# A fused attention and mixture-of-experts kernel: two heads' tails share one block of 128 rows

**Profiler page.** How to read it: one execution, slowest core, us unless ns; L and a number is a source line. 1 busy time by engine, 2 the same in 40 slices (tenths; PEclk the granted TensorE clock), 3 DMA queues, 4 the chain that set the end, 5 groups by cost and what they waited for, 6 DMA issues and landing times.

```text
span 906.9 us, 17566 instructions
## 1 busy us (share of the span) xinstructions
PE 861.1 (95%) x5202; PEld 769.7 (85%) x5203; DVE 435.1 (48%) x926; ACT 366.7 (40%) x700; POOL 262.9 (29%) x259
## 2 busy tenths in 40 slices
PE   4999999999927999999999999989999999999997
PEld 3989898989826888888888888789999999999995
DVE  6677777777689466283879000045131312213020
ACT  4666766676753343344343344334121212112111
POOL 3333333322445555454656443221010000000000
PEclk9999999999967999999999999999999999999999
DMA  6544555557447463463665311144010010000001
GB/s 173 157 118 125 136 139 143 148 138 200 135 133 249 152 203 116 142 220 101 222 211 174 120 36 35 59 119 137 35 35 24 24 36 24 1 36 1 35 1 35
DMA packets 51136, 98.10 MB, mean 108 GB/s; under 512 B 24024, under 2 KB 24024, under 8 KB 51104
## 3 DMA queue, kind: packets, MB, share of 16 engines
q1 hardware_dynamic: 44064, 79.83, 30.3%
q0 software_dynamic: 3440, 11.27, 4.2%
q10 hardware_dynamic: 3600, 6.56, 1.9%
HBM read 79.67 MB, written 17.97 MB: 108 GB/s over the span
## 4 chain that ended last, share of the span: by engine, by line
PE 91%; DVE 3%; DMA 2%; issue 1%; ACT 1%; SPq 1%; POOL 0%; DVEq 0%; ACTq 0%
PE m_psH L1308 15%; PE m_psY L1308 15%; PE psO L752 9%; PE o_psU L1556 8%; PE o_psU L1558 8%; PE o_psU L1557 8%; PE psT L737 5%; PE psS L718 4%; PE psS L719 3%; PE o_psD L1556 3%; PE o_psD L1558 3%; PE o_psD L1557 3%; PE m_psT L1335 2%; PE psT L762 2%; DMA kl<-cum_dram 1%
## 5 line engine op out<-in xcount | busy, mean ns | idle before, releaser
L752 PE MATMUL psO<-v_sb,pT 128*128 128x73 f32 (+1 forms) x960 | 117.1, 258 | 0.0
L624 ACT ACTIVATE prob<-negs,rowmin 128x128 f32<-128x128 f32 (+4 forms) x160 | 94.7, 598 | 46.5 <-DVE rowmin L504 46.5
L752 PEld LDWEIGHTS psO<-v_sb,pT 128*128 128x128 f32 (+1 forms) x960 | 104.5, 174 | 8.9 <-issue 5.2
L1308 PE MATMUL m_psH<-wexp,m_x_high 128*128 x400 | 103.4, 401 | 1.0 <-ACT m_x_high L1245 1.0
L1308 PE MATMUL m_psY<-wexp,m_h_high 128*128 x400 | 97.5, 396 | 1.2 <-ACT m_h_high L1256 1.2
L1556 PE MATMUL o_psU<-x_high,wb_high 128*128 128x384 f32 x288 | 97.5, 338 | 0.0
L1558 PE MATMUL o_psU<-x_high,wb_low 128*128 128x384 f32 x288 | 96.3, 334 | 0.0
L1557 PE MATMUL o_psU<-x_low,wb_high 128*128 128x384 f32 x288 | 96.2, 334 | 0.0
L1205 POOL TENSOR_TENSOR m_h_low<-hT,m_h_high 128x512 fp32r<-128x512 f32 x48 | 75.2, 1586 | 70.6 <-ACT hT L1257 70.6
L847 DVE TENSOR_TENSOR wexp<-raw,wexp 128x1024 fp32r<-128x1024 f32 x60 | 93.4, 1561 | 1.9
L504 DVE CUSTOM_DVE_ANT_0 negs<-psS,later 128x128 f32<-128x128 f32 (+4 forms) x160 | 83.8, 539 | 13.4 <-PE psS L719 9.1
(11 more groups left out here) (179 smaller groups left out, 1608.6 us busy)
## 6 DMA issues: line engine op xcount, KB each, us to landing
raw<-in_w SPq DMA_DIRECT2D x64, 512.0 KB, 4.9
qk_raw<-in_qk SPq DMA_DIRECT2D x64, 288.0 KB, 4.2
ys_dram<-y ACTq DMA_DIRECT2D x25, 256.0 KB, 2.0
vT_sb<-in_vT SPq DMA_DIRECT2D x16, 288.0 KB, 3.0
raw<-in_wf SPq DMA_DIRECT2D x6, 768.0 KB, 5.0
v_sb<-in_v SPq DMA_DIRECT2D x32, 128.0 KB, 2.5
x_dram<-xall SPq DMA_DIRECT2D x16, 256.0 KB, 3.5
out_rows_dram<-out_rows SPq DMA_DIRECT2D x16, 256.0 KB, 2.0
```

What stands on the lines that cost most here:

```text
L624: nc.scalar.activation(prob[u][:, 0:keys_of[u]], negs[u][:, :], ACT.Exp, bias=rowmin[u][:, :], scale=-1.0).then_inc(exp_done, 1)
L752: last = nc.tensor.matmul(psO[0:m, p, u * W:(u + 1) * W], pT[u][:, j * m:(j + 1) * m], v_sb[:, p, j, :], start=(j == 0), stop=(j == u))
L1308: return nc.tensor.matmul(out, rows[:, c, :], cols, start=start, stop=stop)
```

**Timings so far.**

| | before |
|---|---|
| time, median of 3 (lowest to highest) | 909.71 us (908.56 to 911.03) |
| the profiled execution: its own time, its span | 908.83 us, 906.9 us |
| busy over the span | PE 95%, PEld 85%, DVE 48%, ACT 40%, POOL 29% |
| of 45 to 91 us (attention) | PE 46.00 us, DVE 34.13, ACT 29.82, POOL 14.03 |
| of 136 to 181 us (attention) | PE 44.91 of 45.00 us, DVE 33.31, ACT 31.21, POOL 14.31 |
| of 250 to 272 us (routing) | PE 6.05 of 22.00 us, DVE 19.81, ACT 12.65, POOL 10.33 |

**Computes.**

```python
def attn(q, k, v, f):                       # (B, H, S, D), f is (B, H, S)
    cum = np.cumsum(np.log(np.clip(f, 1e-4, 1)), axis=-1)
    s = q @ k.T / sqrt(D) + cum[:, :, :, None] - cum[:, :, None, :]   # causal mask
    return softmax(s) @ v
def moe(x):                                 # one expert a token, by cosine similarity
    logits = normed(x) @ normed(expert_emb).T / tau
    e, gate = argmax(logits), softmax(logits)[argmax]
    return gate * (relu(x @ w1[e]) @ w2[e])            # w1 512x1024, w2 1024x512
def moe2(x):
    return max(x @ u1, x @ u2, x @ u3) @ u_out          # u 512x768, u_out 768x512
out = moe2(moe(attn(q, k, v, f).transpose(0, 2, 1, 3).reshape(2304, 512)))
```

**Modification.** Heads are taken in pairs, the same head of two neighbouring batches. A pair has nine steps: four full blocks of the first head, one block (step T) with the 64-row tails of both, four full blocks of the second. The q of the second head is stored with its tail ahead and zeros around, so that one accumulation over both heads gives the scores of both tails; one set of transposes and one set of value products, with the values of both heads side by side (146 columns), serves both. Row minimum, exponentials and copies go by these nine steps. The waits of all engines are counted anew. Tokens now fill 18 blocks, and routing works on 18 instead of 20; the two small DMAs that moved tails are gone. `x` is stored in ten DMAs: the first two batches as three whole groups of blocks, the other two by column parts.

The core of the diff (added lines alone; what they replace stands in the kernel above):

```diff
...
+    d.NC = d.N // P
+    assert d.N % P == 0 and d.NH == 4 * d.HB
+    d.x_stores = 10
...
+    by_act = (0, 1, 2, 3, T, T + 2, T + 4)
+    by_dve = (T + 1, T + 3)
+    assert NB == 5 and S == 4 * P + TAIL and HB % 2 == 0 and sorted(by_act + by_dve) == list(range(STEPS))
+    def columns(i):
+        return i if i < T else i - T - 1
...
+        def store_blocks(eng, first, last, low, high):
+            eng.dma_start(d.x_dram[first * P:last * P, low:high].rearrange("(n p) m -> p n m", p=P),
+                          d.xall[:, first:last, low:high]).then_inc(d.x_stored, 16)
...
+            def pair(i, r, qk=True, vT=True):
+                sp.wait_ge(scores_done, i * STEPS + (T + 1))
+                load_cum(sp, i * 2 + 2, 0)
+                if qk:
+                    next_qk(i + 2, 0)
+                if vT:
+                    next_vT(i + 3, (r + 1) % 2)
+                sp.wait_ge(scores_done, i * STEPS + STEPS)
+                load_cum(sp, i * 2 + 3, 1)
+                sp.wait_ge(pv_done, i * STEPS + (T + 1))
+                load_v(sp, i * 2 + 2, 0)
+                if qk:
+                    next_qk(i + 2, 1)
+                sp.wait_ge(pv_done, i * STEPS + STEPS)
+                load_v(sp, i * 2 + 3, 1)
...
+            with sp.Fori(0, NP // 4) as i:
+                for r in range(2):
+                    pair(i * 2 + r, r)
+            half = NP // 2
+            for i in range(half, NP - 1):
+                if i < half + 3:
+                    sp.wait_ge(x_done, NP)
+                    store_blocks(sp, 3 * (i - half), 3 * (i - half) + 3, 0, DM)
+                if i == half + 4:
+                    sp.wait_ge(x_done, 2 * (half + 4))
+                    for n in range(3):
+                        store_blocks(sp, BS + 3 * n, BS + 3 * n + 3, 0, DM // 2)
+                if i == half + 6:
+                    sp.wait_ge(x_done, 2 * (half + 6))
+                    store_blocks(sp, BS, 2 * BS, DM // 2, DM * 3 // 4)
+                if i >= half + 5:
+                    for n in range(2):
+                        load_expert(sp, d, 0, 0, 2 * (i - half - 5) + n)
+                pair(i, i % 2, qk=i + 2 < NP, vT=i + 3 < NP)
+            for n in range(3):
+                store_blocks(sp, BS + 3 * n, BS + 3 * n + 3, DM * 3 // 4, DM)
...
+            def pair(i):
+                for p in range(2):
+                    pool.wait_ge(q_ready, i * 2 + (p + 1))
+                    split_k(i * 2 + p, p)
+                    copy_q(i * 2 + p, p)
...
+                scale_sums(i, p, n)
+                o = slots(psO[:, p, 0:n * W])
+                blocks = ds(s * BS + p * FULL, FULL)
+                nc.vector.tensor_tensor(d.xall[:, blocks, ds(h * D, D)], o[:, first:n, 0:D],
+                                        rsum[:, p, first:n].unsqueeze(2).to_broadcast([P, FULL, D]), ALU.mult)
+                if p == 1:
+                    for a in range(2):
+                        rows = slice(a * TAIL, (a + 1) * TAIL)
+                        nc.vector.tensor_scalar(d.xall[rows, ds(s * BS + 2 * FULL, 1), ds(h * D, D)
+                                                       ].rearrange("p a c -> p (a c)"), o[rows, a, 0:D],
+                                                rsum[rows, 1, a:a + 1], None, ALU.mult)
+                        nc.vector.tensor_scalar(d.parts[rows, ds(s * BS + 2 * FULL, 1), ds(h, 1), :
+                                                        ].rearrange("p a b e -> p (a b e)"), o[rows, a, D:D + E],
+                                                rsum[rows, 1, a:a + 1], None, ALU.mult)
+                nc.vector.tensor_tensor(d.parts[:, blocks, ds(h, 1), :].rearrange("p n a e -> p n (a e)"),
+                                        o[:, first:n, D:D + E],
+                                        rsum[:, p, first:n].unsqueeze(2).to_broadcast([P, FULL, E]), ALU.mult
+                                        ).then_inc(x_done, 1)
...
+            def pair(i, r, first=False, last=False):
+                for n in range(STEPS):
+                    if n + 2 < STEPS:
+                        row_min(i, r, n + 2)
+                        row_min(i + 1, 1 - r, n + 2 - STEPS)
+                    if n in by_dve:
+                        copy(i, r, n)
+                    if n == 2 and not first:
...
+                        exponentials(i + 1, 0)
+                    if n in by_act:
...
+            pair(NP - 1, 1, last=True, squares=True)
+            square(BS - 1, BS)
+            for n in range(BS, 2 * BS):
...
+            def prepared(i, p):
+                pe.wait_ge(q_ready, i * 2 + (p + 1))
+                pe.wait_ge(k_ready, i * 2 + (p + 1))
+                pe.wait_ge(qa_ready, i * 2 + (p + 1))
+                pe.wait_ge(cum_loaded[p], i * 16 + 16)
+            def scores(i, r, n):
+                at, p = score_bank(r, n), head_of(n)
+                if n == 0:
+                    prepared(i, 0)
+                if n == T:
+                    prepared(i, 1)
+                back = 4 if n < T or n == STEPS - 1 else 3
+                if not (isinstance(i, int) and i * STEPS + n < 4):
+                    pe.wait_ge(rowmin_done, i * STEPS + (n + 1 - back))
+                if n == T:
...
+                            nc.tensor.matmul(psS[:, at + bank, 0:S // 2], qs[:, a, q_tail[a]], kh[:, a, cols],
+                                             start=(a == 0), stop=False)
+                            last = nc.tensor.matmul(psS[:, at + bank, 0:S // 2], qa[:, a, q_tail[a]], kl[:, a, cols],
+                                                    start=False, stop=(a == 1))
...
+                if n == T:
+                    turns = [(j * P, j) for j in range(FULL)]
+                elif n == T + 1:
+                    nc.tensor.transpose(psT[:, bank, 0:P], prob[T][:, FULL * P:NB * P], d.ident[:, :])
+                    turns = [(P, 0)]
+                else:
+                    turns = [(j * P, j) for j in range(b + 1)]
+                for at, j in turns:
...
+                    copied(i, n + 1)
+                if n in (0, T):
+                    pe.wait_ge(v_loaded[p], i * 32 + 32)
+                    pe.wait_ge(ven_copied, i * 2 + (p + 1))
+                    if not (isinstance(i, int) and i == 0):
+                        pe.wait_ge(x_done, i * 2 + (p - 1))
+                if n == T:
+                    for j in range(NB):
+                        last = nc.tensor.matmul(slots(psO[:, 1, 0:2 * W]), pT[T][:, j * P:(j + 1) * P],
+                                                v_sb[:, :, j, :], start=(j == 0), stop=(j == NB - 1))
+                else:
+                    at = (b + 2 * p) * W
...
+            def pair(i, r, first=False, last=False):
+                for n in range(STEPS):
+                    if n + 3 < STEPS:
+                        scores(i, r, n + 3)
...
+    def heads(a):
+        return np.ascontiguousarray(np.swapaxes(a.reshape(B // 2, 2, H, *a.shape[2:]), 1, 2)).reshape(B * H, *a.shape[2:])
+    def tails_ahead(a):
+        return np.stack([a[0::2], np.roll(a[1::2], TAIL, axis=1)], axis=1).reshape(a.shape)
...
```

More of the change, by code:

```diff
@@ L195, in attention, with head_of, used_last @@
     W = D + E + 1
[L197 to L203, removed]
+    NP = NH // 2
+    FULL = NB - 1
+    T = FULL
+    STEPS = 2 * FULL + 1
+    BS = STEPS
+    by_act = (0, 1, 2, 3, T, T + 2, T + 4)
[3 more added lines that the diff above has]
+        return i if i < T else i - T - 1
+    def head_of(i):
+        return int(i > T)
+    def used_last(i):
+        return STEPS if i == T else (FULL + 1 if i > T else FULL)
     s_scan = sem("a_chain")
@@ L243, in attention @@
         later = sb("later", [P, NB * P])
[L244 to L248, removed]
+        tail_later = sb("tail_later", [P, S])
+        keys_of = [(u + 1) * P for u in range(FULL)] + [S]
+        negs = [sb(f"negs{u}", [P, keys_of[u]]) for u in range(NB)]
+        rowmin = [sb(f"rowmin{u}", [P, 1]) for u in range(NB)]
+        prob = [sb(f"prob{u}", [P, (u + 1) * P]) for u in range(NB)]
+        pT_tail = sb("pT_tail", [P, NB * P + P])
+        pT = [pT_tail[:, NB * P:NB * P + P]] + [sb(f"pT{u}", [P, (u + 1) * P])[:, :] for u in range(1, FULL)
+                                                ] + [pT_tail[:, 0:NB * P]]
+        rsum = sb("rsum", [P, 2, FULL + 2])
         logf = sb("logf", [NH, S])
@@ L347, in next_cum @@
[L347 to L354, removed]
-            clear_places()
[L356 to L376, removed]
+            def next_qk(i, p):
+                sp.wait_ge(q_ready, i * 2 + (p - 1))
+                sp.wait_ge(k_ready, i * 2 + (p - 1))
+                load_qk(sp, i * 2 + p, p)
@@ L411, in copy_q, with ven_copy @@
                 hold(pool, pool_passed)
[L412 to L418, removed]
+                nc.gpsimd.tensor_copy(qa[0:D, p, q_at[p]], qs[0:D, p, q_at[p]].bitcast(F32)).then_inc(qa_ready, 1)
+            def ven_copy(i, p):
+                pool.wait_ge(ven_kept, i + 1)
```

(276 more changed lines are left out.)

307 lines of the change are left out of this document (120 added, 187 removed).

**Effect.** Change in run time: +1.8%.

The kernel after takes 926.69 us (median of 4, 924.07 to 928.22) against 910.12 us before: the ratio is 1.0181, with a 95% interval of 1.0153 to 1.0209. It is slower by 16.6 us. In the profiled execution the span grew by 15.3 us (906.9 to 922.2).

A forecast was written before the change was run, and what follows sets the result against it. TensorE was taken to bound attention. From 909.7 us, 10 us were saved (9 over the pairs, 1 in routing) and 5 given back (3 in preparation, 2 at the start): about 905 us, between 892 and 917.

The forecast's parts named there:

- TensorE's work a pair falls by 0.6 us: Attention, tail work of a pair: shared transposes and value products save 0.6 us, or 9 us over 16 pairs.
- The preparation of the second head gives back 0.2 us a pair: Attention, low q and k due at the next pair's step 1: 0.2 us a pair lost, 3 us in all.
- strongest counter-case: Attention: preparation chain or decay rows set every pair's period, 0.5 us or more above the old, 918 us; slower overall 0.26.
- The waits for decay rows, 13.2 us before, stay about the same: Attention, loads queued behind q, k and stores: the waits move, but their 13.2 us sum is little changed.
- 2 us more at the start: Start of the kernel: two extra preparations cost 2 us more.
- 1 us less in routing: Routing, on 18 blocks: may give 1 us more of saving.

**Why the prediction was wrong.**

The prediction said 905 us (892 to 917), faster; the kernel took 926.69 us, 1.8% more than before. **The main cause is a wait: GpSimd makes the low half of the second head's k only after VectorE has made the low half of its q, and the new order of steps leaves too little time for that chain before TensorE needs the result.** With GpSimd's wait for the low q taken out, and nothing else changed, the kernel took 904.74 us, 22 us less. A second, smaller cause is the order in which SyncE issues transfers near the end: with the bulk transfers moved behind the decay rows alone, the kernel took 920.56 us, 6.1 us less.

- *TensorE's work a pair falls by 0.6 us.* Right in kind, too small. With both waits out a pair takes 13.58 us, against 14.69 us before in pairs without a wait, 1.11 us less. The shared block accounts for 0.75 us (2.97 against 3.72 us). Most of the other 0.36 us lies in TensorE's instructions next to the tails: before, the low scores of 384 columns ahead of a tail's transposes took 0.27 us from start to start and the two transposes ahead of its value products 0.31 us, and the same instructions take 0.18 and mostly 0.22 to 0.25 us in the kernel with both waits out, twice a pair. Why they are shorter no run tested.
- *The preparation of the second head gives back 0.2 us a pair.* This is the step that failed: the cost of this wait was about 1.7 us a pair (15.37 us in the kernel after, 13.65 us with the wait out). The place was right (low q at VectorE's step 7, then 1.42 us for the low k and a copy, all due at step 1 of the next pair). The sum of the chain was too short, because VectorE takes its work in order and makes the low q only after it has copied TensorE's transposes of step 7. One turn of the kernel after shows it:

```profile
138.77 0.49 PE L805 MATMUL psT<-ident,prob 128*128 128x128 f32 x3
139.29 0.56 DVE L577 COPY pT<-psT 128x384 f32<-128x384 f32 x1 [0.69 <-PE psT L805]
139.88 0.76 DVE L514 SCALAR_TENSOR_TENSOR qs<-qk_raw,qs 64x576 fp32r<-64x576 f32 x1
140.72 1.43 POOL L425 TENSOR_TENSOR kl<-qk_raw,kh 64x576 fp32r<-64x576 f32 x1 [1.65 <-DVE qs L514]
142.11 0.65 POOL L432 CAST qa<-qs 64x576 fp32r<-64x576 f32 x1
```

  From these transposes to the next shared block, which began at 143.09 us, the chain took 4.32 us; TensorE had work for 3.16 us of it, until 141.93 us, and stood still for the rest. The chain closes to a loop, because TensorE comes to these transposes only after the shared block before: 10.92 us from that block's start at 127.85 us, and 4.32 us more, are the 15.24 us of this pair. So work that TensorE saves after step 7's transposes only lengthens its wait. Before, the copy of q ended at 129.29 us and the scores that use it began at 132.29 us, 3.0 us to spare, so the same wait cost nothing there:

```profile
128.64 0.65 POOL L412 CAST qa<-qs 64x576 fp32r<-64x576 f32 x1
...
132.29 0.38 PE L718 MATMUL psS<-kh,qs 128*128 128x256 f32 x1
```

  The loss of about 1.7 us is more than the 1.17 us of the largest gap, since shorter waits of 0.2 to 0.46 us went with it when the wait was taken out. The prediction's strongest counter-case, that this chain sets the period of every pair at 0.5 us or more above the old one, is what happened in the middle pairs (0.58 us above). Its 918 us was too low, because it left out the loss at the start and in the last pairs.
- *The waits for decay rows, 13.2 us before, stay about the same.* This misread a row: of the 13.2 us in four waits, 12.05 us are the very start of the kernel, where TensorE has nothing to do yet, and only 1.1 us come later. After the change three such waits stand in the last pairs (1.37, 0.88, 3.47 us). They come from the order in which SyncE issues: three stores of `x`, then two loads of expert weights (1 MB), then a store and two such loads stand just ahead of 4.5 KB of decay rows. Moved behind the decay rows, the same transfers cost no wait and the kernel took 6.1 us less; with the other wait also gone, 11.3 us less. With both out it took 893.4 us, 16.6 us under the kernel before.
- *2 us more at the start.* Right: 2.2 to 2.5 us by the trace. VectorE makes the second head's operands first, and the scaled expert embedding comes in two instructions of 1.56 us together where one took 0.65 us; the cast of the second head's k took 1.58 us there, beside GpSimd's low k, where the first head's took 0.44 us. No run tested this.
- *1 us less in routing.* Right: 0.8 us.

How the decay rows come late is seen in the chain of waits of the kernel after, where each line is a start, a duration and the work:

```profile
225.93 0.59 SPq L184
226.56 0.43 SPq L184
227.04 4.26 DMA kl<-cum_dram
...
242.27 0.39 SPq L326
...
242.71 0.62 SPq L184
243.37 1.19 SPq L184
244.60 5.05 DMA kl<-cum_dram
249.65 0.25 issue
249.89 0.55 PE psS L782
```

Line 184 loads expert weights, 512 KB each, and line 326 stores a part of `x`. Much of the lateness comes before the load of decay rows is issued. Before a store SyncE waits until the outputs are ready, and it spends time on issuing the bulk: in the last case the load went out at 244.60 us, 6.60 us after the shared block that frees its buffer had begun (238.00 us), and with the bulk moved behind it 3.89 us after (237.31 and 241.20 us). In the three cases it went out 2.6, 1.1 and 2.7 us later than with the bulk behind, against waits of 1.37, 0.88 and 3.47 us. Once issued, it landed after 4.26 and 5.05 us. That is longer than the 1.34 us at the start of the kernel before, with little ahead of it, but hardly more than the 3.67 to 4.55 us that such loads took later in that kernel, where no wait for them was over 0.6 us. The Trainium skill, "DMA: Bandwidth & Descriptors", section "Two DMAs through the same engine are not ordered", says that within one queue of one DMA engine descriptors start in order; the 5.05 us would fit that, but no run here separates a wait in the queue from the late issue.

**What to carry to other kernels.**

When steps are merged or reordered, write down for each operand when its preparation can start and when it is used, in steps of the new order, and look for loops: what a loop costs is its whole length against the period, with all that an engine has to do in order before each link. A wait that was free with 2 or 3 us to spare can become the limit without being edited. Before a row of waits is put into a sum, see where its longest single wait lies, and issue small urgent transfers ahead of bulk ones and of the waits that the bulk needs.

**What the runs showed of the hardware.**

The wait that cost so much also kept two engines apart. With it, VectorE's low q took 755 ns and GpSimd's copy of q 657 ns on average; without it they took 1472 and 1189 ns, while the low k stayed at about 1420 ns. In the kernel with that wait out, the timeline of both engines shows it:

```profile
135.19 1.43 POOL L425 TENSOR_TENSOR kl<-qk_raw,kh 64x576 fp32r<-64x576 f32 x1 [2.56 <-ACT qs L668]
135.37 0.08 DVE L532 DVE_READ_ACCUMULATOR2_ANT rowmin<- 128x1 f32 x1
135.48 1.76 DVE L513 SCALAR_TENSOR_TENSOR qs<-qk_raw,qs 64x576 fp32r<-64x576 f32 x1
136.57 1.19 POOL L432 CAST qa<-qs 64x576 fp32r<-64x576 f32 x1
```

The low q begins at 135.48 us, while the low k runs to 136.62 us, and ends at 137.24 us, 0.62 us after the low k: about as if it had waited for it and then taken most of its 0.755 us. GpSimd's copy, which overlaps the rest, is longer in turn. The Trainium skill, "SBUF — State Buffer", section "Who interferes with whom", says that a VectorE instruction with two SBUF inputs contends with a GpSimd instruction that reads SBUF, and that the order of issue decides which of them blocks; these durations agree. VectorE's busy time in 15 us rose from 10.0 us (137 to 152 us of the kernel after) to 13.0 us (107 to 122 us with the wait out), in part because shorter pairs put more work into the stretch, and the kernel still gained 22 us: TensorE showed no wait for it.

TensorE's granted clock fell to 0.50, the lower of its two levels (1.2 GHz), from 216 to 219 us, after the wait of 1.37 us that ended at 214.41 us, and from 250 to 253 us, after the wait of 3.47 us; the ten value products of the shared block, 1.22 us from start to start elsewhere, took 2.27 us there (250.88 to 253.15 us). The gaps of 1.17 us in the middle pairs left the clock at 1.00 in the windows from 31 to 213 us. In the run with the bulk transfers moved it fell to 0.50 from 53 to 56 us, after such a gap of 1.17 us that ended at 50.63 us; that execution lost 2.4 us there against the kernel after. The two windows are (stretch, its length, busy time and instructions of PE, PEld, DVE, ACT and POOL, granted clock, DMA share, GB/s), first the kernel after, then that run:

```profile
216.00:219.00 3.00, 3.00 (x15) 3.00 (x14) 0.56 (x1) 1.03 (x3) 0.22 (x1) 0.50 0.60 142
```

```profile
53.00:56.00 3.00, 3.00 (x16) 3.00 (x16) 1.52 (x7) 1.21 (x3) 0.22 (x1) 0.50 0.23 67
```

So gaps of one length sometimes came before a fall of the clock and mostly did not. The same is seen between the experts and `moe2`, where every trace has three waits of 1.2, 1.7 and 1.5 us: in the kernels before and after the clock stays at 1.00 through them, while in the three kernels with one or both of the edits it falls (to a mean of 0.73 to 0.88 over 10 us), and from the first transpose of the experts to the end they take 633.3 to 634.0 us instead of 631.0 us, though none of the edits is in that stage.
